# Step 0's gate chain moved ahead in the order of VectorE and ScalarE, in a fused attention and two-layer mixer kernel

### Which function is being tuned?

```python
def _moe2_ref(x, w_in, conv_w, w_out):
    h = np.maximum(x @ w_in, 0.0)                 # x: 2 x 768 x 512, w_in: 512 x 1024
    hp = np.concatenate([zeros, h, zeros], axis=1)  # one row of zeros on each side of the sequence
    conv_out = np.zeros_like(h)
    for k in range(3):
        conv_out += conv_w[k][None, None, :] * hp[:, k:k + S, :]
    gate = 1.0 / (1.0 + np.exp(-conv_out))
    return (h * gate @ w_out).astype(np.float32)    # w_out: 1024 x 512
```

### What was edited?

Only the order of VectorE's and ScalarE's lists changes, with the counts in `sum_order` that follow from it. TensorE's list and every instruction stay as they were. On VectorE a16 and a167 of unit 0 stand ahead of the block sums T2 and T4; step 0's two taps ahead of the sums a167 of unit 1 and c12 of unit 0; step 0's product ahead of c21 of unit 1; its low half ahead of step 1's first tap and c12 of unit 1; and `b1_low(2)` goes from between the first sums to just before `b1_low(3)`. On ScalarE step 0's sigmoid stands ahead of the relu of c12, and its high half ahead of step 1's tap.

```diff
-        sum_order = [(0, "a16"), (0, "a167"), (0, "c22"), (0, "c21"), (1, "a16"), (0, "c12"), (1, "a167"), (1, "c22"),
+        sum_order = [(0, "a16"), (0, "a167"), (0, "c22"), (0, "c21"), (1, "a16"), (1, "a167"), (0, "c12"), (1, "c22"),
                      (1, "c21"), (1, "c12")]
...
             relu(0, "c21")
             tap(0)
             relu(1, "c11")
+            sigmoid(0)
             relu(0, "c12")
+            relu(1, "c22")
+            gated_top(0)
             tap(1)
-            sigmoid(0)
-            relu(1, "c22")
             relu(1, "c21")
-            gated_top(0)
             keep_p1(2)
             relu(1, "c12")
             tap(2)
...
             b1_less(T3, B22, B12)
+            add(0, "a16")
             b1_less(T2, B22, T1)
-            add(0, "a16")
+            add(0, "a167")
             b1_less(T4, B21, T2)
-            add(0, "a167")
             b1_low(0)
             add(0, "c22")
             b1_low(1)
             add(0, "c21")
             add(1, "a16")
-            b1_low(2)
+            convolve(0, 1)
+            convolve(0, 2)
+            add(1, "a167")
             add(0, "c12")
-            convolve(0, 1)
-            add(1, "a167")
-            convolve(0, 2)
             add(1, "c22")
+            gate(0)
             add(1, "c21")
-            gate(0)
+            gated_low(0)
+            convolve(1, 1)
             add(1, "c12")
-            convolve(1, 1)
-            gated_low(0)
+            convolve(1, 2)
             add(2, "a16")
-            convolve(1, 2)
             convolve(2, 1)
             gate(1)
             convolve(2, 2)
...
             gate(3)
+            b1_low(2)
             b1_low(3)
             gated_low(3)
```

### Where does the old version spend its time?

The page is one execution under the profiler, slowest core; times in us unless marked ns, Lnnn a source line. Parts: engine busy times, 40 slices in busy tenths (PEclk is TensorE's granted clock), DMA queues, the critical chain, the costliest instruction groups (busy, mean ns, idle before and its releaser), DMA issues.

```text
span 335.1 us, 7117 instructions
## 1 busy us (share of the span) xinstructions
PE 325.6 (97%) x2838; PEld 292.6 (87%) x2838; DVE 221.7 (66%) x517; ACT 167.1 (50%) x411; POOL 125.9 (38%) x131
## 2 busy tenths in 40 slices
PE   6898999999999999999999999999999999999995
PEld 6787888889998899889999998989898989999884
DVE  5687886352139980354576786898987677857662
ACT  3687888565233232445601714667736355536532
POOL 7567897756539999302995000000000000000000
PEclk9999999999999999999999999999999999999999
DMA  7778777100303300263000000000000003100005
GB/s 250 222 240 258 241 253 272 42 2 3 127 0 111 94 0 2 69 243 128 0 0 3 0 0 1 2 0 2 0 0 2 0 0 127 63 0 3 1 0 189
DMA packets 9025, 24.72 MB, mean 74 GB/s; under 512 B 1184, under 2 KB 1184, under 8 KB 8992
## 3 DMA queue, kind: packets, MB, share of 16 engines
q1 hardware_dynamic: 8992, 24.26, 22.0%
HBM read 21.11 MB, written 3.15 MB: 72 GB/s over the span
## 4 chain that ended last, share of the span: by engine, by line
PE 88%; DMA 7%; DVE 2%; SPq 1%; issue 0%; DVEq 0%
PE bank L1130 26%; PE bank L1132 26%; PE bank L1131 26%; DMA vw<-in_vw 4%; PE bank L1121 3%; PE bank L1108 3%; PE bank L1088 2%; DMA kT<-in_k 2%; PE bank L1180 1%; DMA qT<-in_q 1%; PE bank L1098 1%; PE bank L1183 1%; DMA out<-obuf_most 1%; SPq L378 0%; DVE obuf_most L955 0%; DVE hbuf L970 0%
## 5 line engine op out<-in xcount | busy, mean ns | idle before, releaser
L610 ACT ACTIVATE P<-P,nmax 128x120 f32<-128x120 f32 x96 | 36.7, 384 | 14.5 <-DVE nmax L846 14.4
L1131 PE MATMUL bank<-wo2l,hg_h 128*128 128x512 f32 x96 | 37.7, 392 | 0.0
L979 DVE SCALAR_TENSOR_TENSOR cbuf<-hbuf,cw,cbuf 128x768 f32<-128x768 f32 x32 | 32.3, 1013 | 6.6 <-ACT cbuf L699 6.4
L1130 PE MATMUL bank<-B_h,A_h 128*128 128x384 f32 x104 | 35.2, 338 | 0.7 <-DVE a L970 0.7
L1132 PE MATMUL bank<-B_h,A_l 128*128 128x384 f32 x104 | 35.0, 336 | 0.0
L1132 PE MATMUL bank<-wsT_h,vn_l 128*128 128x384 f32 x96 | 32.1, 334 | 0.0
L1130 PE MATMUL bank<-wsT_h,vn_h 128*128 128x384 f32 x96 | 32.1, 334 | 0.0
L1131 PE MATMUL bank<-wsT_l,vn_h 128*128 128x384 f32 x96 | 32.1, 334 | 0.0
L527 POOL TENSOR_TENSOR P<-P,rinv 128x480 f32<-128x480 f32 x24 | 23.6, 987 | 17.7 <-DVE rinv L834 17.2
L846 DVE CUSTOM_DVE_ANT_0 P<-bank,mask 128x120 f32<-128x120 f32 x96 | 21.3, 278 | 8.4 <-PE bank L1098 7.9
L553 POOL TENSOR_TENSOR A_l<-A_raw,A_h 128x1024 fp32r<-128x1024 f32 x7 | 18.1, 2629 | 19.5 <-DVE A_raw L886 19.5
(11 more groups left out here) (145 smaller groups left out, 883.8 us busy)
## 6 DMA issues: line engine op xcount, KB each, us to landing
vw<-in_vw SPq DMA_DIRECT2D x16, 288.0 KB, 4.2
kT<-in_k SPq DMA_DIRECT2D x8, 384.0 KB, 5.4
qT<-in_q SPq DMA_DIRECT2D x8, 384.0 KB, 3.6
stage<-in_wsT SPq DMA_DIRECT2D x6, 384.0 KB, 2.9
out<-obuf_most SPq DMA_DIRECT2D x9, 256.0 KB, 2.3
stage<-in_w SPq DMA_DIRECT2D x4, 512.0 KB, 3.5
wo2r<-in_wo SPq DMA_DIRECT2D x4, 512.0 KB, 5.1
wi_most<-in_w_in SPq DMA_DIRECT2D x3, 512.0 KB, 5.2
```

The source lines that it names most:

```text
L610: a.activation(P[:, i % NP_, j, :], P[:, i % NP_, j, :], ACT.Exp, bias=nmax[:, c:c + 1], scale=-1.0, accum_out=rsum[:, c, 0:1]).then_inc(e ...
L979: vv.scalar_tensor_tensor(out=c, in0=h[:, t:t + S], scalar=cw[:, t * GC + gc:t * GC + gc + 1], in1=c, op0=ALU.mult, op1=ALU.add).then_inc( ...
L1130: t_.matmul(dst, lhs[0](c), rhs[0](c), start=first, stop=False, skip_group_check=more)
L1131: t_.matmul(dst, lhs[0](c), rhs[1](c), start=False, stop=False, skip_group_check=more)
```

### How long did it take before?

| what | value |
|---|---|
| median of 3 runs | 337.79 us (337.63 to 339.19) |
| profiled execution | 336.84 us, its span 335.1 us |
| TensorE (PE) busy | 325.6 us, 97% of the span |
| VectorE (DVE) busy | 221.7 us, 66% |
| ScalarE (ACT) busy | 167.1 us, 50% |
| GpSimd (POOL) busy | 125.9 us, 38% |
| chain that ended last | PE 88%, DMA 7%, DVE 2% |
| granted TensorE clock | 0.999 of full speed |

### What was expected?

TensorE was taken as the bound, with at most 1.56 us to win in three breaks. The first projection 1.57 us earlier less roundings, less 0.1 us, gave about 1.4 us off 337.79: 336.4 us, range 335.5 to 337.4.

### Did it help?

The kernel now needs 0.53% less time.

| what | before | after |
|---|---|---|
| median, 22 runs each, side by side | 337.59 us (336.12 to 340.03) | 335.69 us (334.14 to 339.25) |
| ratio after / before | | 0.9947, 95% interval 0.9929 to 0.9965 |
| profiled execution | 336.84 us, span 335.1 | 338.11 us, span 336.4 |
| first matmul of P1 of unit 0 | 204.49 us | 207.34 us |
| from there to the end of the span | 130.61 us | 129.06 us |

The account below looks back on a forecast made before the run.

Parts of the forecast that it names:

- Step 1: TensorE after the three breaks: it has no gap there, so time won reaches the end, at most 1.56 us.
- Step 2: Product P7 of unit 0: its 0.87 us wait for a16 goes, and everything behind moves up by that.
- Step 3: P4 of unit 1: the taps hold a167 until 216.5, so the product loses 0.2 us anew.
- Step 4: Gate chain to the first projection: gate near 217.9, low half near 219.85, TensorE arrives at 221.35; 1.57 us earlier.
- Step 5: Second projection: its low half starts near 226.6, just in time for 227.64; 0.1 us subtracted for it.
- The way to a slower kernel: ScalarE-VectorE handovers delay the second projection by 3 us, kernel 339.5 us; chance of slower by over 0.5% is 0.05.
- Step 6: Batch 1 on VectorE: the two low halves moved back have over 10 us of slack.
- the rival reading: VectorE between 207 and 222 us: its queue is full, and room made in it pays; no chance given.
- its three breaks: TensorE waits at P7 of unit 0 (0.87 us), P3 of unit 1 (0.12) and the first output projection (0.57).
- at most 1.56 us: Upper bound on the gain from TensorE's three remaining breaks before the steady part.

### Why was the prediction right?

**The main cause.** TensorE lost time in two breaks of the gate stage's first two units, and both closed. The first was the product P7 of unit 0, which waited for the sum a16 while VectorE made a block sum (T2) that TensorE did not need yet. The second was the first output projection, which waited for step 0's low half. Moving only the two sums of unit 0 ahead took 0.94 us off the time from the stage's first product to the end (130.61 to 129.67 us); the rest of the change alone, step 0's chain ahead and a low half of batch 1 back, took 0.73 us (to 129.88); both took 1.55 us (to 129.06). Which move within step 0's chain matters most was not tested. In all runs the kernel took 335.69 us against 337.59, ratio 0.9947 (0.9929 to 0.9965), which is 1.2 to 2.4 us and holds the 1.55 of the traces.

**Step 1: behind these breaks TensorE has no gap, so what is won reaches the end.** Right, and shown in both directions. With a16 put behind one more block sum of 0.95 us the wait before P7 rose by 1.01 us and the time from the stage's first product to the end by 1.06. Behind the start of the first projection no matmul of either trace is late by more than 0.04 us, except the projection's second one before the change. All late starts of over 0.04 us from the stage's first product on sum to 1.88 us before the change and 0.24 after; the time from that product to the start of the last matmul fell by 1.60 us (126.38 to 124.78). The Trainium skill, Perfetto Trace Analysis, section Optimization Strategy, says to look for the gaps on the engine that limits and for the instruction that updates the semaphore it waits on. The traces of this case agree: the 1.64 us of late starts that went account for the whole gain, though TensorE is 97% busy both before and after and that share hides them.

**Step 2: the first break, at P7 of unit 0, is worth 0.87 us.** Right in kind, slightly small. Closed alone it was worth 0.94 us. The 0.07 us more is in the matmul after the wait: the one that waited started at 208.50, the next one at 208.75, 0.25 us later and not 0.17.

**Step 3: step 0's taps ahead of a167 of unit 1 would cost 0.2 us at P4 of unit 1.** It happened, at 0.13 us on that product's first matmul and 0.11 on its second. It replaces a delay of the same size that the old order had one product later, at P3 of unit 1 (0.12 and 0.12). The prediction counted that old delay as 0.12 us, its first matmul alone. The two together were a trade and no gain.

**Step 4: step 0's product with h, its low half and the first projection start at 217.9, 219.85 and 221.35 us (219.66, 221.92 and 222.92 before).** They came at 217.93, 219.79 and 221.40 once the later start of the trace after the change (2.85 us) is taken off. Adding the old trace's spacings from one handover between engines to the next along the new order was good to 0.1 us.

**Step 5: the chain of step 1 is now just in time for the second projection, and 0.1 us is taken off for it.** Its low half was placed at 226.6 and came at 226.37, again with 2.85 us taken off. The second projection was wanted at 227.64 and came at 227.63 without a delay. The low half started 1.26 us before it; at the first projection before the change this handover took 1.00 us (221.92 to 222.92), so 0.26 us were to spare and the 0.1 us were not needed. The way to a slower kernel, step 1 coming 3 us later, did not occur.

**Step 6: the low halves of batch 1 that were moved back have over 10 us of slack.** The prediction speaks of two; the change moves one, that of T3, and the other keeps its place. The slack is there: after the change it is made from 236.20 us on, and the product of batch 1 that reads it starts at 262.82. It is also no source of gain. With it put back to its old place, between a16 of unit 1 and step 0's first tap on VectorE, the time from the stage's first product to the end was 129.01 us against 129.06, since VectorE otherwise idles 0.94 us there, waiting for ScalarE's tap. So the rival reading, that VectorE's queue is full there and the room made in it is what pays, falls. It falls a second time with the two sums moved alone: TensorE's wait for step 0's low half did not grow, it stayed at 0.41 us.

**The size.** Predicted 1.4 us, measured 1.8 (1.2 to 2.4) in the times and 1.55 in the traces. The working did not quite agree with itself: its three breaks (0.87, 0.12 and 0.57 us) less the 0.2 lost at P4 and the 0.1 of step 1 make 1.26 us, and its start times, a projection 1.57 us earlier less the 0.1, make 1.47. The start times are the better sum: with the breaks at P7 and P3 the late second matmuls there (0.08 and 0.12 us) go too, which the bound of "at most 1.56 us" had left out. From 1.47 to the measured 1.55: the projection started 1.52 us earlier and not 1.57 (0.05 less), its own second matmul was no longer 0.11 us late, the 0.1 of step 1 was not lost, and between there and the end of the span 0.08 us went again, of which no cause was found. So part of the agreement is luck: small terms of both signs cancelled. Of the rest between the predicted 336.4 us and the measured 335.69, 0.2 us is the kernel before, at 337.59 us in the comparison and 337.79 when the prediction was made. Whether the step from 1.55 to 1.8 is anything but the scatter of the runs is not settled; the interval does not ask for it. The line of 0.5% lies inside the interval, so "faster by over 0.5%" (given a chance of 0.24) and "within 0.5%" (0.71) are about equally borne out.

### What carries over to other kernels?

Where one engine has almost no gaps, list the few it has, and price each from when the engine could have gone on to when it did, the late second instruction behind a wait included. Then walk the new order with the old trace's spacings, and look for what the moved work now stands in front of: here a new delay of 0.24 us took the place of an old one of 0.24. When a change is worth less than the scatter of the start, compare the time from a mark behind the loads to the end, not the spans, and check on an instruction well ahead of the mark that the shift between the traces has stopped changing.

### What did the runs show of the hardware that was not expected?

After a wait TensorE did not fall into its pace at once. Before the change the projection's first matmul waited, and its second one started 0.34 us behind it where the others follow at 0.23; at P7 it was 0.25 against 0.17. The granted clock of those stretches was 1.00, so it was at its 2.4 GHz level throughout. Each wait thus cost 0.08 to 0.11 us more than the late start of the matmul that waited (0.87 and about 0.57 us). The short delays at P3 and P4 of unit 1 show the same, with 0.10 to 0.12 us more. The cause was not tested.

The start of the kernel scatters more than the change is worth: in six traces the first product of the gate stage started between 203.43 and 207.49 us, 4.1 us apart, although nothing ahead of it differs between the six kernels. All of it arises in the first 56 us. Of the 2.85 us by which the trace after the change is behind, 2.78 are there at the first scores, behind the 2.71 us wait for q. The latest of the six, the kernel with the low half put back, started its first scores at 5.64 us, only 0.66 later than the kernel before, and lost the rest further on, in a wait for the load of vw and in what followed it:

```profile
36.83 1.02 PE L1180 MATMUL bank<-vw,asel 96*32 96x128 f32 x24 [1.91 <-DMA vw<-in_vw]
```

Behind this 1.91 us pause the granted clock was 0.50 between 38 and 40 us, the 1.2 GHz level, and 1.00 again between 41 and 42 us. From 56 us to the gate stage the shifts stand still: against the kernel before, one ScalarE instruction at 56 us (L587) and the first matmul of P1 of unit 0 are both later by 2.85 us after the change, and by 3.00 with the low half put back. The time from that product to the end was 129.06 and 129.01 us in these two kernels, whose order differs only in one harmless place.
